# Attention and MLP on one core: both halves of the product with V in succession

**Trace summary.** The page is one execution under the profiler, slowest core; times in us unless marked ns, Lnnn a source line. Parts: engine busy times, 40 slices in busy tenths (PEclk is TensorE's granted clock), DMA queues, the critical chain, the costliest instruction groups (busy, mean ns, idle before and its releaser), DMA issues.

```text
span 613.5 us, 15343 instructions
## 1 busy us (share of the span) xinstructions
PE 604.7 (99%) x6066; PEld 530.9 (87%) x6066; DVE 466.3 (76%) x804; ACT 402.1 (66%) x632; POOL 246.9 (40%) x242
## 2 busy tenths in 40 slices
PE   8999999999999999999999999999999999999996
PEld 5666666666666689999999999999999999999996
DVE  6878878778878788988668678678686587686774
ACT  5978878878878887956564645637556646447360
POOL 2878888898989555301302204004013022040000
PEclk9999999999999999999999999999999999999998
DMA  5677867777666740102102101121021021010000
GB/s 197 180 229 227 257 184 210 226 224 233 203 190 184 209 111 2 35 1 69 35 2 70 34 34 34 34 67 36 0 68 34 0 68 34 26 42 0 34 0 35
DMA packets 44960, 59.19 MB, mean 96 GB/s; under 512 B 4976, under 2 KB 32688, under 8 KB 44912
## 3 DMA queue, kind: packets, MB, share of 16 engines
q1 hardware_dynamic: 44912, 58.54, 32.2%
HBM read 42.60 MB, written 9.51 MB: 85 GB/s over the span
## 4 chain that ended last, share of the span: by engine, by line
PE 91%; DVE 3%; DMA 2%; ACT 2%; issue 1%; POOL 1%; ACTq 0%; SPq 0%; DVEq 0%; POOLq 0%
PE ps_s L797 13%; PE ps_s L723 12%; PE ps_h L877 10%; PE ps_h L879 10%; PE ps_h L878 10%; PE ps_y L891 9%; PE ps_y L890 9%; PE ps_y L892 9%; PE ps_t L765 7%; PE ps_t L783 1%; DMA start_t<-start_in 1%; DMA wout_raw<-qk_in 1%; DVE m_sb L1279 1%; DVE m_sb L1267 1%; POOL wout_raw L596 0%
## 5 line engine op out<-in xcount | busy, mean ns | idle before, releaser
L877 PE MATMUL ps_h<-xb_h,win_hi 128*128 128x256 f32 x576 | 159.9, 278 | 0.5 <-DVE y_sb L1279 0.5
L879 PE MATMUL ps_h<-xb_h,win_lo 128*128 128x256 f32 x576 | 159.6, 277 | 0.0
L878 PE MATMUL ps_h<-xb_l,win_hi 128*128 128x256 f32 x576 | 159.5, 277 | 0.0
L647 POOL TENSOR_TENSOR x_raw<-x_raw,y_sb 128x256 f32<-128x256 f32 x36 | 34.8, 995 | 228.1 <-DMA y_sb<-r_early 130.8
L1074 ACT ACTIVATE m_sb<-m_sb 128x1024 f32<-128x1024 f32 x35 | 37.1, 1061 | 136.3 <-DVE m_sb L1267 136.1
L1177 DVE TENSOR_SCALAR_CACHE_REDUCE minus_s<-ps_s 128x576 f32<-128x576 f32 x144 | 106.0, 753 | 26.5 <-PE ps_s L723 24.2
L877 PEld LDWEIGHTS ps_h<-xb_h,win_hi 128*128 128x128 f32 x576 | 108.3, 188 | 1.2 <-DVE y_sb L1279 0.7
L879 PEld LDWEIGHTS ps_h<-xb_h,win_lo 128*128 128x128 f32 x576 | 108.2, 188 | 0.0
L878 PEld LDWEIGHTS ps_h<-xb_l,win_hi 128*128 128x128 f32 x576 | 108.1, 188 | 0.0
L890 PE MATMUL ps_y<-wout_hi,gh 128*128 128x256 f32 x360 | 102.0, 283 | 2.1 <-DVE gl L1322 2.1
L891 PE MATMUL ps_y<-wout_lo,gh 128*128 128x256 f32 x360 | 102.1, 284 | 0.0
(11 more groups left out here) (107 smaller groups left out, 1272.2 us busy)
## 6 DMA issues: line engine op xcount, KB each, us to landing
raw_b<-qk_in SPq DMA_DIRECT2D x15, 576.0 KB, 4.8
start_t<-qk_in SPq DMA_DIRECT2D x14, 576.0 KB, 5.0
v_st<-v_in SPq DMA_DIRECT2D x32, 160.0 KB, 3.8
x_transposed<-xt SPq DMA_DIRECT2D x64, 72.0 KB, 3.9
x_raw<-x_transposed SPq DMA_DIRECT2D x9, 512.0 KB, 3.9
y_out<-y_sb SPq DMA_DIRECT2D x18, 256.0 KB, 2.1
qk_b<-qk_a SPq DMA_DIRECT2D x29, 144.0 KB, 2.6
win_raw<-w_in SPq DMA_DIRECT2D x16, 256.0 KB, 4.9
```

The costliest lines, as they stand in the source:

```text
L877: nc.tensor.matmul(o, wh, xb_h[:, k, :], start=(k == 0), stop=False)
L878: nc.tensor.matmul(o, wh, xb_l[:, k, :], start=False, stop=False)
L879: mm = nc.tensor.matmul(o, wl, xb_h[:, k, :], start=False, stop=(k == KC - 1))
```

**Old kernel.**

| | before |
|---|---|
| median of 3 runs | 613.63 us (613.61 to 616.16) |
| profiled execution: time / span | 615.73 us / 613.5 us |
| granted clock of the core | 0.997 |
| PE busy | 604.7 us, 99% |
| VectorE (DVE) busy | 466.3 us, 76% |
| ScalarE (ACT) busy | 402.1 us, 66% |
| GpSimd (POOL) busy | 246.9 us, 40% |
| DVE / ACT / PE busy in 86 to 150 us (attention) | 50.64 / 51.86 / 64.00 of 64 us |

**Computes.**

```python
q_rot, k_rot = rotate(q), rotate(k)          # q, k, v: (4, 8, 576, 64), float32
scores = np.matmul(q_rot, k_rot.transpose(0, 1, 3, 2)) / np.sqrt(D)
scores = scores - np.max(scores, axis=-1, keepdims=True)
attn = np.exp(scores)
attn = attn / (np.sum(attn, axis=-1, keepdims=True) + 1e-09)
x = np.matmul(attn, v)                       # then to (2304, 512)
h = x @ w_in                                 # w_in (512, 2048)
sp = np.where(h > 20.0, h, np.log1p(np.exp(np.minimum(h, 20.0))))
g = h * np.tanh(sp)
out = g @ w_out                              # w_out (2048, 512)
```

**Patch.** PE's, ScalarE's and VectorE's orders of words in an attention step are new: Vb moves from behind S3b to directly behind Va, both behind S0b, and G4b goes ahead of S0b. On the sync engine, the raw rows of pair 2 are loaded ahead of step 0, the first load_raw of a step goes ahead of load_v, and move_qk has one more wait. In the MLP, block 0's third gate and fourth cap go ahead of lower_sums(4), ScalarE's third tanh chain of block 0 goes ahead of x_high_part(1), and in the last block the cap of chunk 2 goes ahead of the sums of chunk 1.

```diff
--- before.py
+++ after.py
@@ -49,9 +49,9 @@
 KEYS = tuple(P * t for t in range(4)) + (S - P,)
 
 
-PE_STEP = "S0a S1a TQ- G1b- S2a S3a G0b- ST Va- S0b G4b- S1b G1a S2b G0a S3b Vb- G4a".split()
-ACT_STEP = "TQ- S0a S1a G0b- G1b- S2a S3a Va- G4b- ST S0b S1b S2b G0a G1a S3b G4a".split()
-DVE_STEP = "S0a S1a TQ- S2a S3a G1b- ST G0b- S0b G4b- S1b S2b G1a S3b G0a Vb- G4a".split()
+PE_STEP = "S0a S1a TQ- G1b- S2a S3a G0b- ST G4b- S0b Va- Vb- S1b G1a S2b G0a S3b G4a".split()
+ACT_STEP = "TQ- S0a S1a G0b- G1b- S2a S3a G4b- ST S0b Va- S1b S2b G0a G1a S3b G4a".split()
+DVE_STEP = "S0a S1a TQ- S2a S3a G1b- ST G0b- G4b- S0b Vb- S1b S2b G1a S3b G0a G4a".split()
 ACT_FIRST = "S0a S1a S2a S3a ST S0b G1a S1b G0a S2b S3b G4a".split()
 DVE_FIRST = "S0a S1a S2a S3a ST S0b S1b G1a S2b S3b G0a G4a".split()
 PE_LAST = "TQ- G1b- G4b- G0b- Va- Vb-".split()
@@ -435,6 +435,8 @@
             def move_qk(e, p, m):
                 if (e, p) == (1, 1):
                     return
+                if p > 1 + e:
+                    sp.wait_ge(qk_moved[e], 32 * (p - 1 - e))
                 sp.wait_ge(rope_done[e], p)
                 sp.dma_start(qk_b[D:P, e, m, :], qk_a[0:D, e, m, :]).then_inc(qk_moved[e], 16)
                 sp.dma_start(qk_b[0:D, e, m, 0:SIDE], qk_a[D:P, e, m, 0:SIDE]).then_inc(qk_moved[e], 16)
@@ -459,17 +461,17 @@
             def first_half(n, m):
                 if real(n + 1):
                     move_qk(0, n + 1, 1 - m)
+                if n > 0 and real(n + 2):
+                    load_raw(0, n + 2)
                 if real(n):
                     load_v(0, n)
-                if real(n + 2):
-                    load_raw(0, n + 2)
                 if real(n - 1):
                     store_x(0, n - 1)
                 if real(n + 1):
                     move_qk(1, n + 1, 1 - m)
 
             def second_half(n, m):
-                if real(n + 2):
+                if n > 0 and real(n + 2):
                     load_raw(1, n + 2)
                 if real(n):
                     load_w(n, m)
@@ -489,6 +491,8 @@
             load_second(0)
             sp.dma_start(id_f[:], ident).then_inc(id_loaded, 16)
             load_second(1)
+            for e in range(2):
+                load_raw(e, 2)
             for n in range(13):
                 step(n, n % 2)
 
@@ -848,7 +852,7 @@
                                 keep_busy(FILL.get(word, 0))
                         else:
                             wait_score_banks(word, n)
-                            pe.wait_ge(v_loaded[side_of(word)], 16 * (p + 1))
+                            wait_turned(side_of(word), p)
                             p_times_v(side_of(word), p, x_bank(word, m))
 
             pe.wait_ge(zeros_set, 1)
@@ -1113,8 +1117,8 @@
             copy_second_h()
             take_reciprocals(1, 1)
             tanh_softplus(0, 1)
+            tanh_softplus(0, 2)
             x_high_part(1)
-            tanh_softplus(0, 2)
             weights_high(5)
             tanh_softplus(0, 3)
             weights_high(6)
@@ -1293,10 +1297,13 @@
                 nc.vector.tensor_tensor(s[:, :, 2, :], g[:, :, 1, 0, :], s[:, :, 1, :],
                                         ALU.subtract).then_inc(s_made, 1)
 
+            def sums(b, c):
+                sums_of_gates(b, c, slice(0, 2), sums_until(b, c))
+
             def prepare(b, c):
                 gate(b, c)
-                if c < 3:
-                    sums_of_gates(b, c, slice(0, 2), sums_until(b, c))
+                if c < CHUNKS - 1:
+                    sums(b, c)
 
             def split_part(b, c, part):
 
@@ -1378,9 +1385,10 @@
             split(0, 0)
             prepare(0, 1)
             split(0, 1)
+            gate(0, 2)
+            cap(0, 3)
             lower_sums(4)
-            cap(0, 3)
-            prepare(0, 2)
+            sums(0, 2)
             split_part(0, 2, 0)
             weights_low(5)
             split_part(0, 2, 1)
@@ -1410,7 +1418,22 @@
             with dve.Fori(1, NB - 2) as b:
                 one_block(b, True)
             one_block(NB - 2, True)
-            one_block(NB - 1, False)
+
+            end = NB - 1
+            cap(end, 1)
+            sum_y_early(end - 1)
+            split_part(end, 0, 0)
+            sum_y(end - 1)
+            split_part(end, 0, 1)
+            gate(end, 1)
+            cap(end, 2)
+            sums(end, 1)
+            split(end, 1)
+            prepare(end, 2)
+            cap(end, 3)
+            split(end, 2)
+            prepare(end, 3)
+            split(end, 3)
             sum_y_early(NB - 1)
             sum_y(NB - 1)
```

**After the run.** Run time went up by 5.8%.

The changed kernel takes 649.57 us (648.80 to 654.98, 6 runs) beside 615.25 us for the kernel before on the same chip: ratio 1.058, 95% interval 1.054 to 1.062. The profiled execution took 650.27 us, its span is 648.0 us, 34.5 us longer than before.

What follows compares the result with a forecast made beforehand. The tensor engine, busy 99% of the span, was taken to bound the kernel; 613.6 us + 22.5 (1.5 us in each of 15 attention steps) - 1.7 at the end = 634.4 us; predicted 634 us, 80% range 623 to 645.

Steps and rivals of the forecast that it cites:

- PE bound, VectorE and ScalarE living off the V halves as rests: Attention step: PE, 99% busy, bounds; VectorE and ScalarE lag and catch up during V products; VectorE's work about 10.56 us.
- While PE runs both V halves (5.05 us), VectorE has 1.87 us of work left: Attention step: VectorE rests 5.05 - 1.87 = 3.2 us at least, so a step takes at least 10.56 + 3.2 = 13.75 us.
- three operations left: Attention step, when Va starts: VectorE still has G0b (0.69), G4b (0.42) and S0b (0.76), 1.87 us.
- The three orders followed word by word: Attention step after Vb: waits for S1b's maximum, then G4a for ScalarE's copy of G1a; about 15 us.
- The 0.4 us that I took off: Attention step: about 15 us was taken as 14.6, 1.5 us more in each of 15 steps, +22.5 us.
- 0.3 us a step for fewer changes of form on PE: PE in attention: one entry into and one exit from the V form less; 15 steps give back 4.5 us at best.
- -1.7 us at the end: Last MLP block: earlier cap starts the last gate about 1.7 us sooner, against PE's 2.1 us wait for gl.
- Loads and block 0's gate under 0.5 us: Loads at the start and block 0's gate in the MLP: worth under 0.5 us, not in the sum.

**Why the prediction had the direction and the mechanism right and the size wrong.**

The kernel became slower by 34.3 us, from 615.3 to 649.6 us; I had said 634 us, 623 to 645. Nearly all of it is one thing: in each of 15 attention steps PE stands in front of the transposes G4a and G4b, and the step takes 15.54 us instead of 13.09 us, +36.8 us in all. Putting only the old orders back into the changed kernel gave a step of 13.08 us and 610.97 us. Each G4 needs the PSUM buffer of a G1, which VectorE and ScalarE must have copied, and before, a V half of 2.6 us stood ahead of G4a, and between G1b and G4b, and covered those copies. Moving the two halves together, away from both places, took that cover away: this is the main cause.

The loss has two causes that lie one behind the other. Copying G1 as early as possible on both engines, V halves still together, brought the step from 15.54 to 14.40 us. Taking half of the columns of maxima and exponentials away as well brought it from 14.40 to 13.11 us. So the late copies are the one cause, 1.14 us a step in this order of taking them away, and the time that VectorE and ScalarE need for maxima and exponentials is the other, 1.29 us. The shares hold for this order only: half columns with the copies late gave 14.91 us, 0.63 us less, and the early copies then gave 1.80 us. That the second cause is mainly VectorE is read from the trace at 14.40 us, where it works 10.3 us and has only PE's long V row and two short gaps as rests; no run took work from VectorE alone with the copies early.

Step by step:

- **PE bound, VectorE and ScalarE living off the V halves as rests: right.** VectorE's work a step was put at 10.56 us; after, it is 15.54 - 4.97 = 10.57 us.
- **While PE runs both V halves (5.05 us), VectorE has 1.87 us of work left and rests at least 3.2 us, so a step takes at least 13.75 us: right as a floor, 0.7 us low as a size.** The rest measured 3.92 us. I let VectorE have three operations left when Va starts. In the trace it was done with ST's maximum 0.4 us before Va began (163.72 against 164.13), since PE still had to do G4b, which waited for the copies of G1b, and S0b, and copies follow each other faster than their durations say (0.61 us where the row says 0.69).
- **The three orders followed word by word gave a step of about 15 us, taken as 14.6, 1.5 us more than before: this is the step that failed, by its size; it measured 15.54 us, 2.45 us more.** This walk had found the wait ahead of G4a for ScalarE's copy of G1a, which measured 1.9 us (by the distance of starts on PE, less the usual 0.24 us), and exchanging G1a and G0a in ScalarE's order alone gave back 7.6 us. The 0.4 us that I took off had no row behind it and cost 15 x 0.4 = 6 us; the walk itself was 0.5 us short, 8 us more. Together 14 us, of the 15 us between 634.4 and 649.6 us. The walk named only G4a; G4b waits too, 0.7 us by the starts, and that it left G4b out may be why it was short.
- **0.3 us a step for fewer changes of form on PE (one entry into the V products and one exit less), as the best case: wrong.** The 0.3 us had no row behind it. With all waits gone the halves together took 13.11 us a step and the old order 13.07 us. The step has one change of form less, four instead of five, since G4b now costs the one that Va cost. Each is worth some 0.1 us, and small delays of 0.15 us, whose cause is open, ate it.
- **-1.7 us at the end: right in cause, half in size.** The earlier cap alone cut PE's wait for the gate from 2.1 to 0.4 us and the end by 3.3 us in the profiled executions, 1.7 us of it the wait and 1.6 us the granted clock, which no longer fell behind it (1.00 instead of 0.64 in 603 to 606 us).
- **Loads and block 0's gate under 0.5 us: too low.** The whole change with the old orders took 610.97 us, the last block's part alone 612.85 us: 1.9 us for the two. The loads alone gave 614.11 beside 615.24 us, ratio 0.998 to 1.000, not told from nothing. Block 0's gate was not tried by itself; one trace of each kernel gives it some 0.7 to 1.3 us, since the stretch from the first to the last hidden product takes 367.5 us in the changed kernel, 366.9 us in it with the old orders, and 368.2 us in the three kernels without it.

The difference of the two spans adds up: 15 x 2.45 = +36.8 us, one fall of the clock in attention +1.6, last hidden product to the end -3.2, the MLP before it -0.7: +34.5 us.

**What to carry to other kernels.**

A long operation in an engine's order is cover for whatever the next word waits for. Before moving one away, list each word behind it, the buffer that it reuses, and when that buffer's last reader ends in its own engine's order; a reader that stands behind a later producer's copy is the first to show. And when following the words one by one gives a number, don't round it without a row: here it was 0.5 us short, and the rounding took off 0.4 us more.

**What the runs showed of the hardware that I had not expected.**

- A wait of PE of 1.7 to 2.1 us could be followed by its clock at the lower level (0.50 of full speed, 1.2 GHz, in a stretch of 2 us), at a cost of 1.6 us a time. It came behind the wait for the gate in the last block in the profiled execution of before, and in four steps of one with the changed orders, while equal waits in other steps and executions left it at 1.00. What decides between the two was not found.
- The profile can name a copy that the program doesn't wait for, where it ends within 0.02 us of the one that counts: the 1.70 us ahead of G4a, given to VectorE (its copy ended at 158.08 us, ScalarE's at 158.06), fell to 1.22 us when ScalarE's order alone was changed.
